# A linear attention and two feed-forward layers on one core: which PSUM bank a chunk borrows, and the order of VectorE's steps around it

### Which function is being tuned?

```python
# 1: linear attention with decay w and bonus u, for each batch and head
for t in range(S):
    cur = einsum('bhd,bhe->bhde', u * k[t], v[t])
    y[t] = einsum('bhd,bhde->bhe', r[t], state + cur)
    state = w[..., None] * state + einsum('bhd,bhe->bhde', k[t], v[t])
# 2: 384 -> 1024 -> 384, a convolution of three tokens and a gate between
h = relu(x @ w_in);  c = conv3(h, conv_w);  x = (h * sigmoid(c)) @ w_out
# 3: layer norm, 384 -> 1536 -> 384, residual
out = x + relu(layernorm(x) * g_ln @ w_ch1) @ w_ch2
```

### What does the change do?

`BORROWED[m]` is true for the second chunk of the units from 1 on. The home bank is now the middle one, bank 1; `hid` 0 is bank 2 and `hid` 1 is bank 0. A chunk's y takes banks 1 and 2 (home and `hid` 0), or banks 0 and 1 (`hid` 1 and home) where `BORROWED` is true, and the waits of `recalled` and of the next tile follow the bank that is borrowed. In `PE_PLAN`, `mm2` 1 stands ahead of the first chunk's `recalled`. In the lists of VectorE, `flow` 6 (`flow` 8 in unit 0) stands ahead of `variance`, the fourth chunk's `x_sum` ahead of `flow` 9 and `newton`, and in unit 0 `x_sum` ahead of `w_low` 9. `decay`, `halfway` and the first state of a batch wait for the semaphore of the chunk before's `recalled` instead of its `y` (`recalled_before`). Where `y` stands right behind `recalled`, its first-half products are issued ahead of the wait for `recalled`.

```diff
+BORROWED = {m: i == 1 and u > 0 for u, c in enumerate(CHUNKS_IN) for i, m in enumerate(c)}
...
 PE_PLAN = [
-    ("mm1", 6), ("mm1", 7), ("recalled", 0), ("scores", 1), ("y", 0), ("kv", 1), ("mm2", 1), ("xt", 0), ("mm2", 2),
+    ("mm1", 6), ("mm1", 7), ("mm2", 1), ("recalled", 0), ("scores", 1), ("y", 0), ("kv", 1), ("mm2", 2), ("xt", 0),
...
-    ("sum_low", 1), ("flow", 7), ("variance",), ("flow", 8), ("w_low", 9), ("x_sum", 6), ("flow", 9), ("scale", 7),
+    ("sum_low", 1), ("flow", 7), ("flow", 8), ("variance",), ("x_sum", 6), ("w_low", 9), ("flow", 9), ("scale", 7),
...
-    ("state", 2), ("scale", 2), ("variance",), ("flow", 6), ("mid", 3), ("x_sum", 2), ("flow", 7), ("flow", 8),
-    ("x_low", 2), ("masked", 3), ("flow", 9), ("newton",), ("x_sum", 3), ("flow", 10), ("flow", 11), ("x_low", 3),
+    ("state", 2), ("scale", 2), ("flow", 6), ("variance",), ("mid", 3), ("x_sum", 2), ("flow", 7), ("flow", 8),
+    ("x_low", 2), ("masked", 3), ("x_sum", 3), ("flow", 9), ("newton",), ("flow", 10), ("flow", 11), ("x_low", 3),
...
-        y_pair, hid = att_hid[:, 0:2, :], [att_hid[:, 1 + i, :] for i in range(2)]
+        hid = [att_hid[:, 2 - 2 * i, :] for i in range(2)]
+        y_pair = lambda m: att_hid[:, 0:2, :] if BORROWED[m] else att_hid[:, 1:3, :]
-        att_ps = [sc_pair[:, i, :] for i in range(2)] + [att_hid[:, 0, :]]
+        att_ps = [sc_pair[:, i, :] for i in range(2)] + [att_hid[:, 1, :]]
...
+        def recalled_before(eng, m):
+            if m > CH:
+                eng.wait_ge(pe_rec, m - CH)
+            else:
+                eng.wait_ge(pe_y, m)
...
             def hid_taken(layer, u, f):
-                if f % 2 == 0:
-                    if at_work["y"] is not None:
-                        pe.wait_ge(dve_x, at_work["y"] + 1)
-                    at_work["hid"], at_work["y"] = (layer, u, f), None
+                if at_work["y"][f % 2] is not None:
+                    pe.wait_ge(dve_x, at_work["y"][f % 2] + 1)
+                at_work["hid"][f % 2], at_work["y"][f % 2] = (layer, u, f), None
...
             def recalled(m):
-                hid_read()
-                at_work["y"] = m
+                hid_read(BORROWED[m])
+                at_work["y"][BORROWED[m]] = m
...
             def y(m):
+                if m >= CH and at_work["recalled"] == m:
+                    for hp in range(NP):
+                        for q in range(2):
+                            value(hp, q, 0)
+                    states_done()
+                    for hp in range(NP):
+                        for q in range(2):
+                            last = value(hp, q, 1)
+                elif m >= CH:
+                    states_done()
+                    for hp in range(NP):
+                        for q in range(2):
+                            for half in range(2):
+                                last = value(hp, q, half)
...
             def decay(m, half=0):
-                act.wait_ge(pe_y, m)
+                recalled_before(act, m)
...
             def new_state(m, half=1):
-                    dve.wait_ge(pe_y, m)
+                    recalled_before(dve, m)
```

More of the change, by code:

```diff
@@ L455, in _, with hid_read @@
             mm = nc.tensor.matmul
-            at_work = {"scores": 0, "means": 0, "hid": None, "y": None}
-            def hid_read():
-                layer, u, f = at_work["hid"]
+            at_work = {"scores": 0, "means": 0, "recalled": None, "hid": [None, None], "y": [None, None]}
+            def hid_read(i):
+                layer, u, f = at_work["hid"][i]
                 if layer == 0:
@@ L488, in scores @@
                     pe.wait_ge(act_cm, at_work["means"])
-                at_work["scores"] = m
+                at_work["scores"], at_work["recalled"] = m, None
                 if m >= CH:
@@ L549, in recalled @@
                             if m % CH or half:
-                                last = mm(y_pair[t, q, cols], rk_of(m)[rows, 0, hp, t], state_of(m, half)[rows, hp, :],
+                                last = mm(y_pair(m)[t, q, cols], rk_of(m)[rows, 0, hp, t], state_of(m, half)[rows, hp, :],
                                           start=hp == 0, stop=False)
                 last.then_inc(pe_rec, 1)
+                at_work["recalled"] = m
             def y(m):
@@ L558, in y @@
                 if m >= CH:
-                    pe.wait_ge(pe_rec, m - CH + 1)
                     pe.wait_ge(ld_v[m % 2], 16 * ((m - CH) // 2 + 1))
@@ L568, in y, with value @@
                     pe.wait_ge(act_set, 2)
[L572 to L579, removed]
+                def value(hp, q, half):
+                    cols, t, at_rows = slice(hp * D, (hp + 1) * D), halves[half], halves[half ^ q]
+                    alone = not c and not half
+                    v = v_turned[m % 2][at_rows, cols] if q else v_of(m)[t, 2 * hp * D:(2 * hp + 1) * D]
+                    return mm(y_pair(m)[t, q, cols], att_half[at_rows, NP * q + hp, :], v,
+                              start=alone, stop=alone or hp == NP - 1)
+                states_done = lambda: pe.wait_ge(pe_rec, m - CH + 1)
+                if m >= CH and at_work["recalled"] == m:
[12 more added lines that the diff above has]
+                                last = value(hp, q, half)
                 for hp in range(NP) if m < CH else ():
@@ L1070, in x_sum @@
                     x = x.rearrange("p (h q d) -> p q h d", h=NP, q=2)
-                    y_ps = y_pair[:, :, 0:NP * D].rearrange("p q (h d) -> p q h d", h=NP)
+                    y_ps = y_pair(m)[:, :, 0:NP * D].rearrange("p q (h d) -> p q h d", h=NP)
                 else:
```

### Where does the old version spend its time?

One profiled execution on the slowest core, in us unless ns is written; L12 is line 12 of the kernel. 1 busy time (PEld: TensorE's weight loads), 2 busy tenths in 40 slices (PEclk: granted clock), 3 DMA queues, 4 the chain that ended last, 5 costly groups with the idle time before them and its releaser, 6 DMA issues.

```text
span 648.2 us, 13036 instructions
## 1 busy us (share of the span) xinstructions
PE 613.7 (95%) x5356; PEld 554.3 (86%) x5356; DVE 398.0 (61%) x647; ACT 304.0 (47%) x654; POOL 136.1 (21%) x145
## 2 busy tenths in 40 slices
PE   9889998999987999989999879999899998999997
PEld 5678897998977998979998779989799987999997
DVE  6899894697442796534874526865348844277344
ACT  3978641495421574412854304844227543165430
POOL 5700252202502203501024022026010220000200
PEclk9999998999988999979999899999799999999999
DMA  8933221203112222021022122120110200010001
GB/s 286 326 120 139 89 88 34 81 7 96 42 35 73 79 72 73 0 65 45 7 73 72 35 72 79 38 78 31 35 49 32 73 2 1 1 43 0 2 1 41
DMA packets 14506, 40.74 MB, mean 63 GB/s; under 512 B 2160, under 2 KB 7408, under 8 KB 14448
## 3 DMA queue, kind: packets, MB, share of 16 engines
q1 hardware_dynamic: 14448, 39.91, 18.9%
HBM read 35.18 MB, written 4.72 MB: 62 GB/s over the span
## 4 chain that ended last, share of the span: by engine, by line
PE 83%; DVE 9%; issue 3%; ACT 2%; DMA 1%; POOL 0%; SPq 0%; ACTq 0%; DVEq 0%
PE acc L476 13%; PE acc L478 13%; PE acc L477 13%; PE att_hid L476 12%; PE att_hid L477 12%; PE att_hid L478 12%; PE att_hid L550 2%; PE att_hid L578 2%; PE sc_ps L496 2%; DVE w_lo L993 1%; PE att_hid L594 1%; DMA raw_n<-rkv_n 1%; DVE dev L1127 1%; PE sc_ps L516 1%; DVE conv_sb L1090 1%
## 5 line engine op out<-in xcount | busy, mean ns | idle before, releaser
L476 PE MATMUL acc<-ring_hi,w_hi 128*128 128x440 f32 (+1 forms) x420 | 157.6, 375 | 0.3 <-DVE ring_lo L1103 0.3
L477 PE MATMUL acc<-ring_lo,w_hi 128*128 128x440 f32 (+1 forms) x420 | 154.1, 367 | 0.0
L478 PE MATMUL acc<-ring_hi,w_lo 128*128 128x440 f32 (+1 forms) x420 | 154.0, 367 | 0.0
L1140 DVE SCALAR_TENSOR_TENSOR ring_lo<-att_hid,ring_hi 128x440 fp32r<-128x440 f32 (+1 forms) x84 | 50.8, 608 | 126.2 <-ACT ring_hi L829 125.8
L476 PE MATMUL att_hid<-x_hi,w_hi 128*128 128x440 f32 (+1 forms) x252 | 97.0, 385 | 8.2 <-DVE raw_n L1074 7.6
L829 ACT ACTIVATE ring_hi<-att_hid 128x440 fp32r<-128x440 f32 (+1 forms) x84 | 44.7, 533 | 121.6 <-PE att_hid L478 121.6
L477 PE MATMUL att_hid<-x_lo,w_hi 128*128 128x440 f32 (+1 forms) x252 | 93.5, 371 | 0.0
L478 PE MATMUL att_hid<-x_hi,w_lo 128*128 128x440 f32 (+1 forms) x252 | 93.0, 369 | 0.0
L476 PEld LDWEIGHTS acc<-ring_hi,w_hi 128*128 128x128 f32 x420 | 81.0, 193 | 6.6 <-issue 0.8
L478 PEld LDWEIGHTS acc<-ring_hi,w_lo 128*128 128x128 f32 x420 | 80.7, 192 | 5.3
L477 PEld LDWEIGHTS acc<-ring_lo,w_hi 128*128 128x128 f32 x420 | 81.0, 193 | 4.8
(11 more groups left out here) (166 smaller groups left out, 965.3 us busy)
## 6 DMA issues: line engine op xcount, KB each, us to landing
raw_n<-rkv_n SPq DMA_DIRECT2D x22, 576.0 KB, 3.8
rk<-rk_t SPq DMA_DIRECT2D x22, 448.0 KB, 4.0
w_raw<-weights SPq DMA_DIRECT2D x10, 768.0 KB, 6.8
out<-x SPq DMA_DIRECT2D x18, 220.0 KB, 2.2
v_turned<-v_odd SPq DMA_DIRECT2D x18, 96.0 KB, 3.7
first_raw_n<-rkv_n SPq DMA_DIRECT2D x2, 576.0 KB, 11.6
first_rk<-rk_t SPq DMA_DIRECT2D x2, 448.0 KB, 8.4
out<-x SPq DMA_DIRECT2D x3, 218.0 KB, 2.1
```

The source lines that it names most:

```text
L476: mm(ps, lh, rh, start=start, stop=False)
L477: mm(ps, lh, rl, start=False, stop=False)
L478: return mm(ps, ll, rh, start=False, stop=stop)
L1140: stt(ring_lo[:, tile % RING, 0:n], hid[f % 2][:, 0:n], 0.0, f32_of(ring_hi[:, tile % RING, 0:n]), ALU.max, ALU.subtract).then_inc(dve_fl, 1)
```

### How long did it take before?

| | |
|---|---|
| timed runs | 648.17, 648.28, 648.68 us: median 648.28 |
| the profiled execution | 650.07 us, of which its span 648.2 |
| PE busy | 613.7 us, 95% of the span |
| VectorE, ScalarE, GpSimd busy | 398.0, 304.0 and 136.1 us |
| granted TensorE clock, mean | 0.970 |
| HBM | 35.18 MB read, 4.72 MB written |

### What was expected?

PE's work bounds the kernel, plus its waits and a low clock. 14.5 + 6.3 + 16.5 + 1.4 + 2.5 - 0.9 - 5.2 = 35.1 us off the median 648.28 gives 613.2 us, range 607 to 621.

### What happened to the run time?

Run time went down by 5.1%.

| | before | after |
|---|---|---|
| timed, median (lowest, highest) | 648.26 us (648.17, 648.68) | 615.23 us (614.82, 615.94) |
| ratio of the two, 95% interval | | 0.949 (0.9474 to 0.9507) |
| profiled execution, its span | 650.07 us, 648.2 | 615.94 us, 614.0 |
| PE busy | 613.7 us, 95% | 599.3 us, 98% |

The change makes the kernel 33.0 us faster, 5.1%; the forecast was 613.2 in a range of 607 to 621.

A forecast was written before the change was run, and what follows sets the result against it.

The forecast's parts named there:

- `flow` ahead of `variance`: VectorE, third chunk, units 0 to 5: PE's six waits of about 2.4 us before `recalled` all go, gaining 14.5 us.
- The fourth chunk's `x_sum`: VectorE, units 1 and 3: run ahead of `flow` 9, it lets `ffn1` 10 follow 3.17 us sooner, twice, gaining 6.3 us.
- `mm2` 1 moved ahead: First chunk, units 1 to 5: y ends 1.8 us later, PE waits 1.0 us at `mm2` 5, costing 5.2 us.
- `ffn1` 8: Units 1 and 3: the third chunk's `x_sum` comes late, a new PE wait of 0.45 us each, costing 0.9 us.
- `ffn1` 0: Units 1 to 5: borrowed bank by chunk and `decay` after `recalled` gain 0.5 us each, 2.5 us; `x2_low` 1 late next.
- The split of y: First-half products ahead of the wait for `recalled`, once in each of units 0 to 5: 0.24 us each, gaining 1.4 us.
- the clock term: Eight stretches behind PE's long waits: without those waits no clock fall, 38.9 us against 55.47, gaining 16.5 us.
- A: Rival, chance 0.10: the new waits at `mm2` 5 let the clock fall, 620 to 629 us.
- B: Rival, chance 0.06: `mm2` 5 doesn't wait because VectorE catches up, so the 5.2 us are not lost: 608.0 us.
- C: Rival, chance 0.05: the third chunk's stall moves to `ffn1` 8, 2.0 us each, six clock falls stay: 638.8 us.
- D: Rival, chance 0.03: slower than before, as VectorE's hold at the first chunk's `x_sum` grows; 653 us with 9 us each.
- E: Rival, chance 0.02: the six waits stay because `recalled` waits for something else: 641.3 us, with A on top 648 and more.

### Why the prediction came out as it did

**Right, term by term.** `flow` ahead of `variance`: 14.5 forecast; `recalled` now starts 0.29 behind the start of the last product instead of 2.76, six times, 14.8. The fourth chunk's `x_sum`: 6.3 forecast, the distance at `ffn1` 10 is 0.20 instead of 3.37, twice, 6.3. `mm2` 1 moved ahead: a wait of 1.0 in five units forecast, 1.03 measured and shown as the cause by two experiments, one that undid it (5.1 back) and one that moved `mm2` 2 ahead as well (2.6 us of waits in each unit). `ffn1` 8: 0.45 in units 1 and 3 forecast, 0.55 in unit 1, of which the profile calls 0.39 idle; in unit 3 it is 0.27, because PE lost 0.29 shortly before, for which the trace shows no releaser. `ffn1` 0: 0.5 a unit forecast, 0.48 measured, and what was named as late next (`x2_low` 1) is what it waits for. Unit by unit, by the start of the next unit's first product, the gain is 5.4, 7.5, 4.8, 7.8, 5.0 and 3.7 us; the terms gave 5.8, 7.7, 4.9, 8.0, 5.1 and 3.7.

**A size that was off: the clock and y.** The eight stretches went from 55.47 to 39.77 us, 15.7; the terms that lie in them gave 16.5 + 4 x 0.24 - 0.9 = 16.6. The largest piece is unit 0, 5.05 us where 4.73 was worked out: half of the state products does not make that stretch shorter (5.05 to 5.06 in units 2, 4 and 5, with all of them), where I took off 0.23. The split of y gave 0.1 to 0.2 each in place of 0.24. So the profiled span fell by 34.2 us and not by 35.1.

**The step that was off: from the profiled execution to the median.** "The work is the same, so I take the difference off the median." The work is the same, but the clock isn't. The profiled execution had the most low time of the three profiled ones of this kernel, 36.6 us against 33.1 and 26.6, and its 650.07 us at a mean clock of 0.970 fit the timed runs at that clock (649.96 to 651.15), not the median. The 16.5 us of the clock term were therefore the gain of that execution, and the 1.8 us between it and the median are most of the 2.0 by which the forecast was too low. That its own time less the sum, 650.07 - 35.1 = 615.0, comes so near to the measured 615.23 is in part luck: the terms were 0.9 too large, the profiled execution after, 615.94, was 0.7 above its median, and the starts happen to agree (`ffn1` 0 of unit 0 at 70.31 and 70.48; in the two other profiles of before at 69.05 and 69.26).

**Two readings that were wrong.** The sixth low slice of the earlier trace rows is 29, not 26; nothing was worked out from it, but six low slices for eight falls show that this line hides some. And three runs within 0.5 us made 0.2% look like what can be told from no change; 21 later runs of the same kernel spread over 5.0 us.

**What the clock costs.** Between the profiled executions of before, one us of low clock cost 0.42; for the 36.6 us of the first that makes 15.4, near the 15.7 by which the eight stretches shrank (the split of y and the waits at `ffn1` 8 are in that too). The Trainium skill's rule ("TensorE: Matmul & The Clock Gate", Terms), by which the prediction gave 18.3, came out too high. Why wasn't tried.

**Rivals.** A fell: the clock stayed up behind waits of 0.9 and, with `mm2` 2 ahead too, of 1.67 us. B fell, `mm2` 5 waits. C fell in its size: `ffn1` 8 waits, but 0.55 and 0.27 us in two units instead of 2.0 in six, and the clock stays up. D and E fell with the rows of after.

**Open.** Why a wait of 2.41 us brings the clock down in one place and execution and not in another wasn't settled: the waits are the same in all three profiles of before, the falls aren't. Nor was the order of the waits in y tried alone, nor `decay` behind `recalled`.

### What carries over to other kernels?

Where the engine that bounds a kernel waits, look at what stands in front of the awaited step on the other engine's list; a 0.6 us step behind a 2.9 us one that nobody needs yet costs the difference, and here three quarters as much again in clock (15.7 to 21.1 us, both kinds of long wait taken together). The same reading applies to the edit itself: moving work ahead of a step that another engine waits for holds everything queued behind that wait, which cost 5.1 us here and was visible before the run as a missing idle time behind `x_sum`. And where the clock falls in one execution and not in another, compare executions at the same mean clock, or profile the kernel several times before choosing a base.

### What did the runs show of the hardware that I had not expected?

- The same eight waits, six of 2.41 us and two of 3.01, brought TensorE's clock to 0.50 behind all eight in two profiles of the kernel before and behind six in a third; with the fourth chunk's `x_sum` moved, the six of 2.41 us did so four times. Waits of 1.67 us didn't in five of five.
- The time of a kernel with such waits goes with the clock that an execution was granted: 633.4 to 641.2 us at 0.990 to 0.978 for one, 646.2 to 651.2 at 0.978 to 0.970 for the kernel before. The five kernels at 0.998 to 1.000 whose waits are at most 1.3 us long spread over 0.5 to 1.4 us each. Spread alone is no sign of falls, though: the kernel with two waits of 3.0 us left spreads over 1.4 as well (0.991 to 0.994), and the one with waits of 1.67 us over 2.6 at an unchanged 0.999.
- In one pair of kernels, the wait for PE's own earlier products cost 0.18 us where it stood last among the waits and 0.29 where it stood ahead of another; other edits lie between the two.
